# Three-stage f32 kernel: preparation work reordered at the stage borders, and sums of weights moved from VectorE to GpSimd

### What does this kernel compute?

```python
# attention: q, k, v are (8, 8, 576, 64)
kv = einsum('bhsd,bhse->bhde', k, v)
out = einsum('bhsd,bhde->bhse', q, kv)
x = out / sqrt(mean(out * out, axis=-1) + 1e-6) * g_norm      # reshaped to 4608 x 512
# first mlp: w1, w2, w3 are 512 x 768, w_out is 768 x 512
h = maximum(maximum(x @ w1, x @ w2), x @ w3)
x = h @ w_out
# second mlp: w_in is 512 x 2048, w_out is 2048 x 512
r = maximum(x @ w_in, 0)
y = (s * (r * r) + b) @ w_out
```

### What was edited?

On VectorE, the sums of w_in's pairs 3 to 7 and all of `sum_wo2` go away; GpSimd, which had nothing to do after the first w_out's sums, does them in a list of its own. The loads of parts 6 and 7 of the second w_out go from the last chunk's second step to its first. In the first batch, the splits of the first stage's weights stand at other places of VectorE's list, whole instead of in parts, and GpSimd starts on the sums of weight 3 after a later wait. At the border to the last product, the rounding, summing and splitting of its first tile's blocks stands among the finishing work of the last step of `x @ w_in` instead of behind it, and block S2 is summed before S3. In the first and last chunks ScalarE finishes row2 after two PSUM copies instead of ahead of them.

```diff
@@ -526,10 +526,6 @@
                     store_row2(n - 1)
                 if c == NCH - 1 and i > 0:
                     sp.wait_ge(m_done[3], n)
-                    if i == 1:
-                        sp.wait_ge(y_ready, 4 + 7 * c)
-                        load_wo2(6)
-                        load_wo2(7)
                     if i <= 6:
                         load_wo2(i - 1)
                     if i == 2:
@@ -539,6 +535,11 @@
                             load_raw(k, 0)
                 if n > 0:
                     store_row1(n - 1)
+                if n == STEPS - NP:
+                    sp.wait_ge(y_ready, 4 + 7 * c)
+                    sp.wait_ge(m_done[3], n)
+                    load_wo2(6)
+                    load_wo2(7)
             store_row2(STEPS - 1)
             store_row1(STEPS - 1)
...
@@ -587,7 +588,7 @@
 
                 pool.wait_ge(w_in[n], 32)
                 if n == 3:
-                    pool.wait_ge(x_new_ready, PAIRS)
+                    pool.wait_ge(x_ready, 5)
                 elif n == 4:
                     pool.wait_ge(x_ready, 7)
                 elif n > 4:
@@ -607,6 +608,27 @@
             for p in range(NE):
                 pool.wait_ge(e_in[p], 32)
                 sum_w(e_sum[p], pool.wait_ge, e_summed, 4 * p)
+            for i in range(3, NP):
+                pool.wait_ge(win_wo2_in[i], 32)
+                if i == 3:
+                    pool.wait_ge(win_summed, 12)
+                sum_w(win_sum[i], pool.wait_ge, win_summed, 4 * i)
+
+            def sum_wo2(j):
+
+                t = [wo2_sum[j][:, k, :] for k in range(7)]
+                m = 4 * DEPTH.index(j)
+                pool.wait_ge(win_wo2_in[j], 64)
+                nc.gpsimd.tensor_tensor(t[V3], t[D22], t[V1], ALU.subtract).then_inc(wo2_summed, 1)
+                pool.wait_ge(wo2_summed, m + 1)
+                nc.gpsimd.tensor_tensor(t[V1], t[V1], t[D11], ALU.subtract).then_inc(wo2_summed, 1)
+                pool.wait_ge(wo2_summed, m + 2)
+                nc.gpsimd.tensor_tensor(t[V2], t[D22], t[V1], ALU.subtract).then_inc(wo2_summed, 1)
+                pool.wait_ge(wo2_summed, m + 3)
+                nc.gpsimd.tensor_tensor(t[V4], t[D21], t[V2], ALU.subtract).then_inc(wo2_summed, 1)
+
+            for j in DEPTH:
+                sum_wo2(j)
 
 
         @block.tensor
@@ -1084,6 +1106,8 @@
                 more = not at_end(b)
                 for n in range(Q):
                     copy_tu2(b, n, par)
+                    if at_start(b) and n in (3, 6):
+                        round_w(5 if n == 3 else 8)
                     if n in (1, 4, 7):
                         copy_h21(b, n - 1, m, par)
                     if n == 0 and not at_start(b):
@@ -1139,7 +1163,7 @@
                         if n == 8:
                             round_x(b + 1, 4)
                         if at_start(b):
-                            for w in {0: (3,), 1: (4,), 3: (5, 6), 4: (7,), 6: (8,)}.get(n, ()):
+                            for w in {0: (3,), 1: (4,), 3: (6,), 4: (7,)}.get(n, ()):
                                 round_w(w)
                     else:
                         if n == 4:
@@ -1233,15 +1257,14 @@
                 copy_eu3(c, 1)
                 if last:
                     round_win(0)
+                    round_win(1)
                 elif c > 0:
                     round_h(c + 1, 2)
                     round_h(c + 1, 3)
                     round_h(c + 1, 4)
                 copy_y21(c, 0)
                 copy_y21(c, 1)
-                if last:
-                    round_win(1)
-                else:
+                if not last:
                     for s in range(2 if c == 0 else 5, 7):
                         round_h(c + 1, s)
...
@@ -1338,7 +1361,6 @@
                     copy_c21(n - 1)
                 if n == 0:
                     round_win(2)
-                    round_win(3)
                 elif c == 0 and i < 5:
                     round_win(i + 3)
                 if c + 1 < NCH:
@@ -1346,22 +1368,25 @@
                         round_y(c + 1, k)
                 elif i >= 2:
                     round_wo2(6 if i == 2 else i - 3)
-                if n > 0:
+                crowded = c in (0, NCH - 1)
+                if n > 0 and not crowded:
                     finish_row2(n - 1)
                 if n + 1 < STEPS:
                     copy_s1(n + 1)
                 copy_u3(n)
+                if n == 0:
+                    round_win(3)
+                if n > 0 and crowded:
+                    finish_row2(n - 1)
                 if n > 0:
                     finish_row1(n - 1)
                 if c + 1 == NCH:
                     if i == 2:
                         round_wo2(7)
                     if i == 7:
+                        round_g(A11, 0)
                         round_wo2(5)
-                        round_g(A11, 0)
             copy_c21(STEPS - 1)
-            finish_row2(STEPS - 1)
-            finish_row1(STEPS - 1)
 
             def copy_bs1(t):
@@ -1397,24 +1422,30 @@
                     act.wait_ge(out_stored[t % 2], 32 * (t // 2))
                 nc.scalar.activation(out_sb[t % 2][1][:, 0:N2], out_x[t % 2], ACT.Copy).then_inc(o21_ready, 1)
 
-            for t in range(-1, TILES):
+            round_g(S1, 0)
+            copy_bs1(0)
+            round_g(S2, 0)
+            round_g(A12, 0)
+            finish_row2(STEPS - 1)
+            finish_row1(STEPS - 1)
+            round_g(S3, 0)
+            round_g(A11, 1)
+            round_g(A22, 0)
+            round_g(S4, 0)
+            for t in range(TILES):
                 ahead = t + 1 < TILES
+                copy_bu2(t)
                 if ahead:
                     round_g(S1, t + 1)
-                if t >= 0:
-                    copy_bu2(t)
-                if ahead:
                     round_g(S2, t + 1)
                     round_g(A12, t + 1)
-                if t >= 0:
-                    copy_bu3(t)
+                copy_bu3(t)
                 if ahead:
                     round_g(S3, t + 1)
                     copy_bs1(t + 1)
                 if t + 2 < TILES:
                     round_g(A11, t + 2)
-                if t >= 0:
-                    copy_o21(t)
+                copy_o21(t)
                 if ahead:
                     round_g(A22, t + 1)
                     round_g(S4, t + 1)
@@ -1474,16 +1505,14 @@
                 nc.vector.tensor_tensor(x_lo[:, s, :, :], x_source(s), x_hi[:, s, :, :].bitcast(F32),
                                         ALU.subtract).then_inc(x_ready, 1)
 
-            def split_w(n, s=slice(0, 7)):
+            def split_w(n):
 
                 if n < POOL_W:
                     dve.wait_ge(w_hi_ready, n + 1)
                 else:
                     dve.wait_ge(w_rounded, n - POOL_W + 1)
-                split = nc.vector.tensor_tensor(w_lo[n][:, s, :, :], w_sum[n][:, s, :, :],
-                                                w_hi[n][:, s, :, :].bitcast(F32), ALU.subtract)
-                if s.stop == 7:
-                    split.then_inc(w_ready, 1)
+                nc.vector.tensor_tensor(w_lo[n][:, :, :, :], w_sum[n][:, :, :, :], w_hi[n][:, :, :, :].bitcast(F32),
+                                        ALU.subtract).then_inc(w_ready, 1)
 
             def h_free(b, n, m, par):
@@ -1707,10 +1736,6 @@
                             attention("T0", 1)
                         else:
                             split_x(b, 3)
-                    elif at_start(b) and n in (1, 3, 4, 6, 7):
-                        split_w(3 if n == 1 else n + 1)
-                    elif at_start(b) and n == 5:
-                        split_w(6, slice(4, 7))
                     elif at_end(b) and n in (6, 8):
                         split_e(n // 2 - 3, 0)
                     elif at_end(b) and n == 7:
@@ -1751,6 +1776,8 @@
                         max_h12(b, n - 1, par)
                     elif n == 0 and not at_start(b):
                         max_h12(b - 1, Q - 1, 1 - par)
+                    if at_start(b) and n == 1:
+                        split_w(3)
                     if more:
                         if n in (1, 4):
                             attention(f"N{n // 2}", b + 1)
@@ -1772,8 +1799,8 @@
                                 sum_x(b + 1, step)
                             if not at_end(b, 1):
                                 attention("T0", b + 2)
-                    if n == 4 and at_start(b):
-                        split_w(6, slice(0, 4))
+                    if at_start(b) and n in (2, 3, 4, 5, 6):
+                        split_w(n + 2)
                     if n == 0:
                         if at_start(b):
                             sum_x(0, 4)
...
@@ -1836,6 +1859,7 @@
                     for part in range(4):
                         split_first_y(part)
                     sum_win(0)
+                    sum_win(1)
                 else:
                     if c == 0:
                         split_h(c + 1, 0)
```

(93 more changed lines are left out.)

### Where does the old version spend its time?

How to read it: one execution, slowest core, us unless ns; L and a number is a source line. 1 busy time by engine, 2 the same in 40 slices (tenths; PEclk the granted TensorE clock), 3 DMA queues, 4 the chain that set the end, 5 groups by cost and what they waited for, 6 DMA issues and landing times.

```text
span 1428.5 us, 25459 instructions
## 1 busy us (share of the span) xinstructions
PE 1380.2 (97%) x10028; PEld 1354.0 (95%) x10028; DVE 1019.2 (71%) x1472; ACT 755.2 (53%) x1219; POOL 48.6 (3%) x52
## 2 busy tenths in 40 slices
PE   7889999999999999999999999999879999999998
PEld 5789999999999999999899999999879999999998
DVE  5777777676767768888885665756897776677763
ACT  5565555555555535555575665656664444444442
POOL 4410000000000020000000000000000000000000
PEclk9899999999999999999999999999999999999999
DMA  9322322322232044544634535444564343434330
GB/s 247 85 84 68 108 76 81 104 74 83 78 102 65 19 143 167 221 155 148 192 107 150 154 106 158 132 124 140 175 187 139 128 135 133 132 126 140 132 120 30
DMA packets 197974, 176.77 MB, mean 124 GB/s; under 512 B 53472, under 2 KB 166112, under 8 KB 197856
## 3 DMA queue, kind: packets, MB, share of 16 engines
q1 hardware_dynamic: 194656, 173.97, 39.0%
q10 hardware_dynamic: 3200, 1.18, 0.3%
HBM read 104.33 MB, written 70.78 MB: 123 GB/s over the span
## 4 chain that ended last, share of the span: by engine, by line
PE 55%; DVE 5%; ACT 1%; issue 1%; DMA 1%; SPq 0%; DVEq 0%; ACTq 0%
PE pair L627 31%; PE pair L912 25%; DVE win_lo L1628 1%; DMA wo_sum<-in_moe_w_out_dram 1%; DVE g_lo L1956 1%; DVE y_lo L1661 0%; ACT win_hi L1200 0%; DVE row L1911 0%; DVE y_sum L1649 0%; ACT row L1310 0%; DMA g_raw<-g_scratch 0%; DVE win_sum L1621 0%; DVE win_sum L1619 0%; DVE wo_lo L1930 0%; DVE row L1903 0%
## 5 line engine op out<-in xcount | busy, mean ns | idle before, releaser
L627 PE MATMUL pair<-x_hi,w_hi 128*128 128x288 f32 x1008 | 306.3, 304 | 11.9 <-DVE h_sb L1517 4.6
L627 PE MATMUL pair<-x_lo,w_hi 128*128 128x288 f32 x1008 | 300.5, 298 | 0.0
L627 PE MATMUL pair<-x_hi,w_lo 128*128 128x288 f32 x1008 | 299.4, 297 | 0.0
L912 PE MATMUL pair<-wo_hi,g_hi 128*128 128x256 f32 x1008 | 287.0, 285 | 7.7 <-DVE g_lo L1956 5.8
L912 PE MATMUL pair<-wo_lo,g_hi 128*128 128x256 f32 x1008 | 286.6, 284 | 0.0
L912 PE MATMUL pair<-wo_hi,g_lo 128*128 128x256 f32 x1008 | 286.5, 284 | 0.0
L627 PEld LDWEIGHTS pair<-x_hi,w_hi 128*128 128x128 f32 x1008 | 192.1, 191 | 17.6 <-issue 7.4
L912 PEld LDWEIGHTS pair<-wo_hi,g_hi 128*128 128x128 f32 x1008 | 194.7, 193 | 8.7 <-DVE g_lo L1956 6.4
L912 PEld LDWEIGHTS pair<-wo_hi,g_lo 128*128 128x128 f32 x1008 | 194.9, 193 | 0.0
L912 PEld LDWEIGHTS pair<-wo_lo,g_hi 128*128 128x128 f32 x1008 | 194.9, 193 | 0.0
L627 PEld LDWEIGHTS pair<-x_hi,w_lo 128*128 128x128 f32 x1008 | 192.6, 191 | 0.0
(11 more groups left out here) (186 smaller groups left out, 2666.9 us busy)
## 6 DMA issues: line engine op xcount, KB each, us to landing
g_scratch<-row SPq DMA_DIRECT2D x96, 384.0 KB, 2.7
g_raw<-g_scratch SPq DMA_DIRECT2D x72, 512.0 KB, 3.6
h_scratch<-h_sb SPq DMA_DIRECT2D x24, 576.0 KB, 3.6
h_raw<-h_scratch SPq DMA_DIRECT2D x6, 2304.0 KB, 8.6
y_scratch<-y_sb SPq DMA_DIRECT2D x12, 768.0 KB, 4.7
y_raw<-y_scratch SPq DMA_DIRECT2D x6, 1536.0 KB, 7.6
out_dram<-out_sb SPq DMA_DIRECT2D x36, 256.0 KB, 2.4
q_in<-in_q_dram SPq DMA_DIRECT2D x60, 144.0 KB, 2.7
```

The lines of the kernel that those rows point to most:

```text
L627: mm = nc.tensor.matmul(bank, w[:, kt, :], m[:, kt, :], start=start and kt == 0 and n == 0, stop=kt == kts - 1 and n == 2, skip_group_chec ...
L912: mm = nc.tensor.matmul(bank, g[k][:, j, :], w[j][:, m, :], start=start and place == 0 and n == 0, stop=place == NP - 1 and n == 2, skip_g ...
```

### How long did it take before?

| what | value |
|---|---|
| time, median of 3 runs | 1431.13 us (1429.72 to 1432.56) |
| the profiled execution's own time | 1430.39 us |
| its span in the trace | 1428.5 us |
| TensorE matmuls busy | 1380.2 us (97%) |
| VectorE busy | 1019.2 us (71%) |
| ScalarE busy | 755.2 us (53%) |
| GpSimd busy | 48.6 us (3%) |
| DMA, mean | 124 GB/s |

### What was predicted before the run?

TensorE was taken to bound the kernel almost everywhere, leaving gains only at stage borders where it idles or runs at a low clock. 7 + 7 + 5 + 2 - 3 = 18 us saved, 1431 - 18 = 1413 us, between 1404 and 1424 us.

### What happened to the run time?

Run time went down by 0.89%.

The changed kernel takes 1418.1 us (median of 4 runs, 1417.28 to 1418.88) where the kernel before takes 1431.32 us on the same chip: a ratio of 0.9911 (95% interval 0.9895 to 0.9926), 13.2 us less. (The table of before has three of that kernel's runs, this median four.) The profiled execution took 1418.88 us, its span is 1417.1 us; that of before was 1428.5 us, so the two traces hold 11.4 us of the difference.

The account below looks back on a forecast made before the run.

Parts of the forecast that it names:

- The load wait on VectorE goes in the last chunk: 7 us: Start of w_in's last chunk: earlier loads and a GpSimd list take a 4.95 us load wait off VectorE; 7 of 12.0 us back.
- The first tile's blocks are prepared earlier: 7 us: Border to the last product: first tile's blocks prepared earlier and in order of use; 7 of 10.7 us back.
- In the first batch: 5 us: First batch: 2 us weight split no longer ahead of attention's work, GpSimd off VectorE during first x splits; 5 of 22.6 us.
- The 10.4 us that I put down to the clock there: First batch's stretch: granted clock of 0.87 of full speed, worth about another 10.4 us beside 12.2 us of idle matmuls.
- At the border to w_in: 2 us, because five pairs' sums leave VectorE: Border to w_in: five pairs' sums leave VectorE, busy 72.13 of 80 us there; 2 of 6.5 us back.
- The two engines slow each other: minus 3 us: GpSimd's added sums beside VectorE's work: each engine slows the other, adds come late; 3 us taken off the savings.
- the 58 us expected: GpSimd's added work: 52 more sums at 1.12 us each, about 58 us.
- The prediction's sum: Whole kernel: 7 + 7 + 5 + 2 - 3 = 18 us saved.

### Why was the prediction right in sign and range, and wrong at the last border?

**The main cause.** The kernel became 13.2 us faster (1431.32 to 1418.1 us) chiefly because, in two short stretches, long preparation entries no longer stand ahead of the short adds and PSUM copies that TensorE needs. These stretches hold 8.7 of the 11.4 us between the two traces. At the border to w_in the new order of sums and roundings saves 4.3 us over nine steps: with the old order there put back and the sums left on GpSimd they took 70.97 instead of 65.65 us and the kernel 1423.36 us, and with the new order and the sums back on VectorE they still took 65.57 us. In the last batch of the first stage (batch 7), one sum of h per step instead of two saves 4.35 us; with the pairs put back that stretch took 26.36 instead of 22.42 us. The last chunk of w_in gives 6.0 us more, but the border after it takes 5.3 us back, so there the net is 0.75 us.

**"The load wait on VectorE goes in the last chunk: 7 us."** About right: 6.0 us between steps 42 and 47. The reason was half told. With the sums back on VectorE but the loads early the gain was 2.7 us (42.43 for 45.14 us), with the sums on GpSimd but the loads late 1.9 us (43.24 us), so neither part alone brings the whole: late loads hold ScalarE's rounding for 5.75 us and the PSUM copy behind it. Both runs kept a third part, row2 finished behind the PSUM copies; it was never undone alone, and its share is not known.

**"The first tile's blocks are prepared earlier: 7 us."** This is the step that failed: the border took 54.16 us for 48.87, a loss of 5.3. I counted only the first tile's waits. Tile 0 did begin 2.25 us earlier (9.11 us after the last step's u2 copy instead of 11.36), but the second tile's blocks came later. SyncE issues their loads only when VectorE has formed the first tile's sum S3, and the new order puts three splits and the sum S2 ahead of S3. It also lets VectorE stand 3.51 us for a load with the last rows of w_in behind it, where the old order squared these rows in that time. The loads went out 23.6 us after the last step's u2 copy instead of 15.9 us, and in both traces 0.03 us after S3 had ended. Over nine traces the border's length roughly follows that moment (15.9 us and 48.9; 19.7 and 51.8; 20.1 and 51.0; 23.6 to 23.8 and 54.2 to 55.3; 27.6 and 59.1). With just the rows and S3 put ahead the loads went out at 20.1 us, the border took 3.1 us less and the kernel 1413.48 us. Moving only the PSUM copy for which TensorE was seen to wait 4.75 us did nothing (54.31 us): TensorE then waited 6.35 us for a later copy.

With the whole old order at this border back, and all else as changed, 3.0 us of the loss stayed. There the split of w_out's part 5 came 2.4 us later than in the kernel before, counted from the last step's u2 copy: its load went out 2.6 us later, behind a row that is finished later in the new order of the last chunk, and its sums took 1.6 us more on GpSimd than on VectorE. Which of the two counts for how much was not isolated.

**"In the first batch: 5 us."** 0.94 us in the profiled execution; in the other seven traces with the same first batch the stretch took 67.6 to 70.0 us for the 72.69 of before, which is 2.7 to 5.1 us. There is only one trace of before, and no run put this part back alone, so the size is open. The reason given, less waiting, is hardly seen: from 30 to 110 us TensorE stood idle for 12.2 us before, 11.4 us in the changed kernel and 11.0 to 12.5 us in the other seven traces, while the granted clock rose from 0.87 to 0.91, and to 0.91 to 0.96 in the other seven. (The 10.4 us that I put down to the clock there came from all 80 us; over the 67.85 us in which TensorE worked it is 8.8 us.)

**"At the border to w_in: 2 us, because five pairs' sums leave VectorE."** The size was too small (4.3 us) and the reason wrong: with all sums back on VectorE these steps took 65.57 us, as with GpSimd (65.65). VectorE's 72.13 busy of 80 us read like a limit, but what TensorE waited for was an s1 copy on ScalarE behind a 1.70 us rounding.

**"The two engines slow each other: minus 3 us."** They do, but between steps 0 and 47 of w_in it cost less than that. GpSimd's busy time rose by 62.1 us, near the 58 us expected. In the last chunk GpSimd bore most: its 32 sums took 37.1 us together. A sum of 128x256 took 0.74 us alone and up to 2.40 us beside VectorE in the last chunk, where VectorE takes 0.42 us for the same sum; VectorE's split of 2.02 us became 2.56 us at times, and its square of 0.96 us became 1.49 us. An undisturbed step of w_in takes 7.28 us. The nine steps at the border to w_in took 0.13 us more than nine of these (65.65 for 65.52), and the five of the last chunk 2.7 us more (39.10 for 36.40), so 2.7 us bounds what the slowing can have cost there. What it cost at the border after them is not isolated. The timelines of GpSimd and of VectorE, changed kernel:

```profile
993.67 0.74 POOL L622 TENSOR_TENSOR wo_sum<-wo_sum 128x256 f32<-128x256 f32 x1
...
996.12 2.40 POOL L628 TENSOR_TENSOR wo_sum<-wo_sum 128x256 f32<-128x256 f32 x1
```

```profile
995.48 2.44 DVE L1940 TENSOR_TENSOR wo_lo<-wo_sum,wo_hi 128x1792 fp32r<-128x1792 f32 x1 [2.25 <-ACT wo_hi L1292]
997.84 1.49 DVE L1934 SCALAR_TENSOR_TENSOR row<-row 128x768 f32<-128x768 f32 x1
```

GpSimd's sum starts at 996.12 us, within the split that ends at 997.92 us (995.48 + 2.44), and ends 0.60 us after it: about its own time alone, as if it had waited for the split. The Trainium skill, page "SBUF — State Buffer", section "SBUF: two separate sides", says that a VectorE instruction with two inputs in SBUF and a GpSimd instruction that reads SBUF take a pair of ports by turns, each for the whole instruction, the other one blocking; the trace agrees. The Trainium skill, page "GPSIMD Engine Reference", section "4.1 Engine selection", has a two-input operation about twice as slow on GpSimd; here it was 0.74 for 0.42 us, 1.8 times.

**Not in the sum: batch 7, 4.35 us.** The stretch from 500 to 525 us had 2.6 us of idle time and a clock of 0.93, but I did not connect the new places of the sums of h with it. The prediction's sum was 18 us and 13.2 us were measured. That these lie so near each other is partly luck: one gain was missed, one was twice the forecast, and one predicted gain was a loss.

### What carries over to other kernels?

When the lists of in-order engines are reshuffled at a border between stages, follow each moved entry to its last consumer, through the DMA queue too: here one sum of the first tile stood later in VectorE's list, SyncE waited for that sum, and behind the wait stood the loads of the next tile. A wait of TensorE for a named copy is often only where the delay shows; before moving that copy, look at what its engine would wait for next. Give long entries (2 us here) a step each, behind the short ones TensorE needs, before moving work to another engine: at the border to w_in the order alone brought what the new engine was thought to bring.

### What did the runs show of the hardware that was not expected?

Work moved from VectorE to GpSimd costs GpSimd far more than it gives VectorE: the 32 sums of the second w_out took 0.42 us each on VectorE, and on GpSimd 1.16 us on average, with a median of 1.54 us for the first of each four and 0.74 us when alone (views by line, sums on VectorE and changed kernel):

```profile
L1921 DVE TENSOR_TENSOR wo_sum<-wo_sum x8: 417/422/426, 982.1 to 1032.2; 128x256 f32<-128x256 f32 x8
```

```profile
L622 POOL TENSOR_TENSOR wo_sum<-wo_sum x8: 738/1544/2264, 984.3 to 1029.9; 128x256 f32<-128x256 f32 x8
```

In the new order it pays all the same, as it takes a wait for a load off an engine with other work in its list: with these sums on VectorE the last chunk and the last border together took 101.51 us, with them on GpSimd 93.26 us. The kernel before, with its own order and its sums on VectorE, took 94.01 us there. A low granted clock after a stall adds to its price: in batch 7 before, the wait was 2.6 us, the granted clock was 0.83 from 520 to 530 us, and the stretch lost 4.35 us.
